# First head pair of an attention and two-MoE kernel: loaded twice and split in place instead of split once and placed by DMA

**Trace summary.** One profiled execution on the slowest core, in us unless ns is written; L12 is line 12 of the kernel. 1 busy time (PEld: TensorE's weight loads), 2 busy tenths in 40 slices (PEclk: granted clock), 3 DMA queues, 4 the chain that ended last, 5 costly groups with the idle time before them and its releaser, 6 DMA issues.

```text
span 864.0 us, 14029 instructions
## 1 busy us (share of the span) xinstructions
PE 830.4 (96%) x4716; PEld 765.4 (89%) x4716; DVE 534.7 (62%) x1102; ACT 436.9 (51%) x838; POOL 286.6 (33%) x367
## 2 busy tenths in 40 slices
PE   3999999999999999999999998999999999999994
PEld 2999999999978888888888887989999999999982
DVE  3899999999975546544554774663646464555520
ACT  1889887988864545544454543342524343342310
POOL 3778788878530000000000033422041322314131
PEclk8999999999999999999999998999999999999998
DMA  8787788777546324333232246374574654646021
GB/s 213 187 228 217 205 227 236 211 210 177 169 128 213 104 97 147 122 96 96 77 98 73 98 162 220 119 250 124 173 230 134 214 160 147 198 133 200 20 72 28
DMA packets 60432, 134.21 MB, mean 155 GB/s; under 512 B 9380, under 2 KB 12708, under 8 KB 60372
## 3 DMA queue, kind: packets, MB, share of 16 engines
q1 hardware_dynamic: 51988, 113.77, 44.4%
q0 software_dynamic: 7568, 18.18, 6.3%
q10 hardware_dynamic: 816, 1.50, 0.8%
HBM read 80.91 MB, written 28.23 MB: 126 GB/s over the span
## 4 chain that ended last, share of the span: by engine, by line
PE 94%; DVE 2%; DMA 1%; ACTq 1%; issue 1%; ACT 0%; POOL 0%; SPq 0%; POOLq 0%; DVEq 0%
PE banks L1168 84%; PE banks L1216 7%; PE banks L1444 1%; PE banks L1424 1%; ACTq L936 1%; DMA k_lm<-bits 1%; DMA k_raw<-in_k_dram 0%; PE banks L1336 0%; DVE xT_l L1561 0%; DVE pT_l L1561 0%; DVE probs L1616 0%; PE banks L1385 0%; DVE o_sum L1853 0%; ACT xT_h L1103 0%; POOL out_dram L885 0%
## 5 line engine op out<-in xcount | busy, mean ns | idle before, releaser
L1168 PE MATMUL banks<-xT_h,experts 128*128 128x400 f32 (+2 forms) x576 | 153.1, 335 | 3.1 <-DVE xT_l L1561 3.1
L1168 PE MATMUL banks<-hT_h,experts 128*128 128x400 f32 (+1 forms) x448 | 116.1, 342 | 0.0
L1168 PEld LDWEIGHTS banks<-xT_h,experts 128*128 128x128 f32 x576 | 106.1, 192 | 4.1 <-DVE xT_l L1561 3.9
L1114 ACT ACTIVATE hT_h<-banks 128x400 fp32r<-128x400 f32 (+2 forms) x64 | 29.7, 465 | 149.8 <-PE banks L1168 149.6
L1616 DVE TENSOR_SCALAR_CACHE_REDUCE probs<-banks 128x768 f32<-128x768 f32 x96 | 91.9, 957 | 21.4 <-PE banks L1168 17.1
L855 POOL DMA_INDIRECT x_sorted<-x_all,sl_lo x12 | 14.1, 1177 | 264.8 <-issue 250.0
L965 ACT CAST pT_h<-banks 128x384 fp32r<-128x384 f32 x192 | 83.2, 485 | 35.0 <-PE banks L1216 34.7
L1561 DVE SCALAR_TENSOR_TENSOR pT_l<-banks,pT_h 128x384 fp32r<-128x384 f32 x192 | 97.1, 547 | 4.0 <-ACT pT_h L965 3.7
L956 ACT ACTIVATE probs<-probs,neg_max 128x768 f32<-128x768 f32 x96 | 91.1, 949 | 16.4 <-DVE probs L1616 15.4
L1168 PE MATMUL banks<-xT_l,experts 128*128 128x400 f32 (+2 forms) x288 | 96.6, 336 | 0.0
L1941 DVE SCALAR_TENSOR_TENSOR hT_l<-banks,hT_h 128x400 fp32r<-128x400 f32 (+2 forms) x64 | 33.5, 523 | 96.9 <-ACT hT_h L1114 96.9
(11 more groups left out here) (241 smaller groups left out, 1843.6 us busy)
## 6 DMA issues: line engine op xcount, KB each, us to landing
stage_all<-in_moe_w_dram SPq DMA_DIRECT2D x64, 512.0 KB, 4.3
wi_raw<-in_moe_w_in_dram SPq DMA_DIRECT2D x48, 256.0 KB, 2.9
wo_raw<-in_moe_w_out_dram SPq DMA_DIRECT2D x48, 256.0 KB, 2.7
x_sorted<-empty_row SPq DMA_DIRECT2D x7, 1548.0 KB, 6.7
xs<-x_sorted SPq DMA_DIRECT2D x14, 403.1 KB
k_hh<-k_pair_h SPq DMA_DIRECT2D x28, 192.0 KB
q_raw<-in_q_dram SPq DMA_DIRECT2D x8, 384.0 KB, 4.9
k_raw<-in_k_dram SPq DMA_DIRECT2D x8, 384.0 KB, 5.5
```

The source lines that it names most:

```text
L1114: nc.scalar.activation(hidden(n)[0], banks[:, n % 2, 0:width(n // ECH)], ACT.Relu).then_inc(h_high, 1)
L1168: ins = mm(o, lhsT, rhs, start=first and n == 0, stop=last and n == len(pairs) - 1)
```

**Old kernel.**

- median of 3 runs: 864.76 us (863.4 to 865.49)
- profiled execution: 866.02 us, span 864.0 us
- busy share of the span: TensorE, weight load, VectorE, ScalarE, GpSimd: 96, 89, 62, 51, 33%
- chain that ended last: TensorE's share: 94%
- mean granted TensorE clock: 0.986

**Reference program.**

```python
q_bits = (np.einsum('bhsd,dk->bhsk', q, proj) > 0)      # k_bits alike
q_bucket = np.sum(q_bits * 2 ** np.arange(6), axis=-1)  # k_bucket alike
mask = q_bucket[:, :, :, None] == k_bucket[:, :, None, :]
scores = np.where(mask, scale * q @ k.T, -1e9)
attn = softmax(scores);  x = attn @ v                   # then x: (1536, 512)
h = x @ w_in
x = (h * np.clip(h + 3, 0, 6) / 6) @ w_out
# then noisy gates, two of 8 experts for each token, relu(x @ w1[e]) @ w2[e], weighted sum
```

**Patch.** The first pair gets tiles of its own, one for each head, and each head is loaded into both partition halves (two DMAs for each of q and k of a head; k of head 0 on ScalarE's queue). ScalarE writes the high parts straight into k_hh and q_hl; VectorE (head 0) and GpSimd (head 1) write the low parts over the halves where the scores read them; GpSimd writes q into q_hm. A hash with a projection that holds its high part in both halves (both_q, both_k, from a third block of the projection input) replaces the common hash of the pair; the signs land in rows 64 to 75, and VectorE writes them straight into k_lm and q_hm. Head 1 is loaded behind head 0, and its two hashes stand in TensorE's order behind the scores of units 1 and 2. Pair 1 and all later ones are handled as before.

```diff
@@ scalar queue: head 0 of k, then the high parts
+            for at in (slice(0, D), slice(D, P)):
+                act.dma_start(first_k[0][at, :], k_in[0, 0:D, :]).then_inc(first_k_loaded[0], 16)
             act.wait_ge(proj_loaded, 16)
+            nc.scalar.copy(both_k, proj_f[:, 2, :]).then_inc(both_high, 1)
+            nc.scalar.activation(both_q, proj_f[:, 2, :], ACT.Copy, scale=-1.0).then_inc(both_high, 1)
+
+            def first_highs(h):
+                act.wait_ge(first_k_loaded[h], 32)
+                nc.scalar.copy(k_hh[0][h], first_k[h]).then_inc(first_k_high, 1)
+                act.wait_ge(first_q_loaded[h], 32)
+                nc.scalar.activation(q_hl[0][h], first_q[h], ACT.Copy, scale=-SCALE).then_inc(first_q_high, 1)
+
+            first_highs(0)
+            act.wait_ge(first_k_bits, 1)
+            nc.scalar.activation(k_lm[0][0][D:KMASK, :], k_lm[0][0][D:KMASK, :].bitcast(FP32), ACT.Copy, scale=BIG) \
+                .then_inc(first_k_spread, 1)
+            first_highs(1)
...
-            act.wait_ge(q_loaded, 16)
-            nc.scalar.activation(q_pair_h, q_raw, ACT.Copy, scale=-SCALE).then_inc(q_high, 1)
-            act.wait_ge(k_loaded, 16)
-            nc.scalar.copy(k_pair_h, k_raw).then_inc(k_high, 1)
-            act.wait_ge(k_high, 1)
-            for h in range(2):
-                for tiles, row, part in ((k_hh, 0, k_pair_h), (k_hh, D, k_pair_h), (k_lm, 0, k_pair_l)):
...
@@ sync queue
-            load_all(0)
-            sp.wait_ge(q_high, 1)
-            first_q(0)
-            first_q(1)
...
+            def load_head(raw, src, h, loaded):
+                for at in (slice(0, D), slice(D, P)):
+                    sp.dma_start(raw[h][at, :], src[0, h * D:(h + 1) * D, :]).then_inc(loaded[h], 16)
+
+            load_head(first_q, q_in, 0, first_q_loaded)
+            sp.wait_ge(first_k_loaded[0], 32)
+            sp.wait_ge(first_q_loaded[0], 32)
+            load_head(first_k, k_in, 1, first_k_loaded)
+            load_head(first_q, q_in, 1, first_q_loaded)
             load(v_raw, v_in, 0, v_loaded)
-            sp.wait_ge(k_split, 1)
+            sp.wait_ge(first_q_low, 1)
+            sp.wait_ge(first_q_copied, 1)
+            sp.wait_ge(first_k_low, 1)
             load_all(1)
@@ gpsimd
+            def first_copy(h):
+                pool.wait_ge(first_q_loaded[h], 32)
+                nc.gpsimd.tensor_scalar(q_hm[0][h][0:D, :], first_q[h][0:D, :], -SCALE, 0.0, ALU.mult, ALU.add) \
+                    .then_inc(first_q_copied, 1)
+
+            def first_scale(h):
+                pool.wait_ge(first_q_copied, h + 1)
+                nc.gpsimd.tensor_scalar(first_q[h][D:P, :], first_q[h][D:P, :], -SCALE, 0.0, ALU.mult, ALU.add) \
+                    .then_inc(q_scaled, 1)
+
+            zero_pads(k_lm[0], pads_zeroed)
+            first_copy(0)
+            zero_pads(q_hm[1], own_pads)
+            zero_pads(k_lm[1], pads_zeroed)
+            first_copy(1)
+            pool.wait_ge(first_k_high, 2)
+            nc.gpsimd.tensor_tensor(k_lm[0][1][0:D, :], first_k[1][0:D, :], k_hh[0][1][0:D, :].bitcast(FP32), ALU.subtract) \
+                .then_inc(k_split, 1)
+            pool.wait_ge(first_q_high, 2)
+            first_scale(1)
+            pool.wait_ge(q_scaled, 1)
+            nc.gpsimd.tensor_tensor(q_hl[0][1][D:P, :], first_q[1][D:P, :], q_hl[0][1][D:P, :].bitcast(FP32), ALU.subtract) \
+                .then_inc(q_split, 1)
...
-            for h in range(2):
-                split_v(h, 0)
+            pool.wait_ge(k_split, 1)
+            pool.wait_ge(q_split, 1)
+            split_v(0, 0)
+            pool.wait_ge(first_v_split, 1)
+            pool.wait_ge(first_k_bits, 2)
+            nc.gpsimd.tensor_tensor(k_lm[0][1][D:KMASK, :], k_lm[0][1][D:KMASK, :].bitcast(FP32),
+                                    big[D:KMASK, :].to_broadcast([2 * NBITS, S]), ALU.mult).then_inc(k_bits_ready, 1)
+            pool.wait_ge(k_bits_ready, 1)
+            split_v(1, 0)
@@ tensor
-            first_hashes()
-            pe.wait_ge(first_placed, 16 * QK_DMAS // 2)
+            first_k_hash(0)
+            first_q_hash(0)
+            pe.wait_ge(first_q_copied, 1)
+            pe.wait_ge(bits_ready, 1)
+            pe.wait_ge(first_k_spread, 1)
             scores(0, 0, 0, 0, True)
...
                             if is_first(m) and g + 1 == RUN:
-                                pe.wait_ge(*placed(0, 1))
+                                pe.wait_ge(first_q_copied, 2)
+                                pe.wait_ge(bits_ready, 2)
+                                pe.wait_ge(k_bits_ready, 1)
                             scores(n + 1, (g + 1) % 2, r2, c2, is_first(m) and g == 0)
+                        if is_first(m) and g == 0:
+                            first_k_hash(1)
+                        if is_first(m) and g == 1:
+                            first_q_hash(1)
...
+            def first_k_hash(h):
+                pe.wait_ge(first_k_high, h + 1)
+                for n, pair in enumerate(((both_k, k_hh[0][h]), (both_k[0:D, :], k_lm[0][h][0:D, :]))):
+                    if n == 1:
+                        pe.wait_ge(*((first_k_low, 1) if h == 0 else (k_split, 1)))
+                    for half in range(2):
+                        ins = mm(banks[:, (TURNED, PVB)[h] + half, 0:HALF], pair[0], pair[1][:, half * HALF:(half + 1) * HALF],
+                                 start=n == 0, stop=n == 1)
+                ins.then_inc(hash_ready, 1)
+
+            def first_q_hash(h):
+                pe.wait_ge(first_q_high, h + 1)
+                pe.wait_ge(*((first_q_low, 1) if h == 0 else (q_split, 1)))
+                if h == 1:
+                    pe.wait_ge(first_k_bits, 2)
+                for half in range(2):
+                    cols = slice(half * HALF, (half + 1) * HALF)
+                    ins = products(banks[:, PVB + half, 0:HALF],
+                                   [(rest_q, q_hl[0][h][0:D, cols]), (both_q, q_hl[0][h][:, cols])])
+                ins.then_inc(first_q_hashed, 1)
@@ vector
+            low_part(rest_q, proj_f[0:D, 2, :], both_q[0:D, :], -1.0).then_inc(both_ready, 1)
+            low_part(both_k[D:P, :], proj_f[D:P, 2, :], both_k[D:P, :]).then_inc(both_ready, 1)
+
+            dve.wait_ge(first_k_high, 1)
+            low_part(k_lm[0][0][0:D, :], first_k[0][0:D, :], k_hh[0][0][0:D, :]).then_inc(first_k_low, 1)
+            dve.wait_ge(first_q_high, 1)
+            low_part(q_hl[0][0][D:P, :], first_q[0][D:P, :], q_hl[0][0][D:P, :], -SCALE).then_inc(first_q_low, 1)
...
+            def first_bits_of_k(h):
+                dve.wait_ge(hash_ready, h + 1)
+                bank = (TURNED, PVB)[h]
+                nc.vector.tensor_scalar(k_lm[0][h][D:KMASK, :].rearrange("p (h n) -> p h n", h=2),
+                                        banks[D:KMASK, bank:bank + 2, 0:HALF], 0.0, wanted[D:KMASK, :],
+                                        ALU.is_gt, ALU.is_equal).then_inc(first_k_bits, 1)
...
+            first_bits_of_k(0)
+            first_bits_of_q(0)
...
                             clamp(n + 1, g + 1, is_first(m) and g < 2)
+                        if is_first(m) and g < 3:
+                            (lambda: first_bits_of_k(1), lambda: first_bits_of_q(1), low_proj)[g]()
```

More of the change, by code:

```diff
@@ L146, in build @@
             bits = sb("bits", [P, S], FP32, phase)
+            both_q = sb("both_q", [P, P], FP32R, phase)
+            both_k = sb("both_k", [P, P], FP32R, phase)
+            rest_q = sb("rest_q", [D, P], FP32R, phase)
+            wanted_q = sb("wanted_q", [P, 1], FP32, phase)
             q_hl, q_hm, k_hh, k_lm = [], [], [], []
@@ L157, in build @@
             o_part = [sb(f"o_part{i}", [P, HALF], FP32, phase) for i in range(2)]
-            proj_f = o_part[0][:, 0:2 * P].rearrange("p (s n) -> p s n", s=2)
+            proj_f = o_part[0].rearrange("p (s n) -> p s n", s=3)
             o_raw = sb("o_raw", [P, HALF], FP32, phase)
@@ L163, in build @@
             empty_row = sb("empty_row", [P, ROW], FP32, phase)
+        with ExitStack() as phase:
+            first_q = [q_raw, sb("first_q", [P, S], FP32, phase)]
+            first_k = [k_raw, sb("first_k", [P, S], FP32, phase)]
         with ExitStack() as phase:
@@ L221, in build @@
         own_pads = sem("own_pads")
-        first_placed = sem("first_placed")
+        first_q_loaded = [sem(f"first_q_loaded{h}") for h in range(2)]
+        first_k_loaded = [sem(f"first_k_loaded{h}") for h in range(2)]
+        both_high = sem("both_high")
+        both_ready = sem("both_ready")
+        first_q_high = sem("first_q_high")
+        first_q_low = sem("first_q_low")
+        first_k_high = sem("first_k_high")
+        first_k_low = sem("first_k_low")
+        first_q_copied = sem("first_q_copied")
+        first_q_hashed = sem("first_q_hashed")
+        first_k_bits = sem("first_k_bits")
+        first_k_spread = sem("first_k_spread")
+        first_v_split = sem("first_v_split")
```

(92 more changed lines are left out.)

**Estimate beforehand.** TensorE, busy nearly without a break from the first scores, was taken as the bound: first scores 9 us earlier, unit 3 5.7, pair 1's hash 4.6, taken as 4.5 kept to the end: 860.2 us, range 857.6 to 862.6.

**Outcome.** New time over old: 1.0032, so close to no change.

| | before | changed |
|---|---|---|
| median | 864.84 us (863.4 to 866.07) | 867.88 us (866.5 to 868.4) |
| ratio, 95% interval | | 1.0032 (1.0021 to 1.0042) |
| the same pair of kernels, timed again | 864.72 us (863.35 to 866.35) | 866.21 us (863.96 to 868.08), 1.0015 (1.0003 to 1.0027) |
| profiled execution, span | 866.02 us, 864.0 us | 866.5 us, 864.7 us |

Slower, by 3.0 us and then by 1.5, where 4.5 less was forecast. So spans are not compared here, only the stretches that the change touches.

A forecast was written before the change was run, and what follows sets the result against it.

The forecast's parts named there:

- 4.5 less: Whole kernel: the gain in us taken from pair 1's hash going 4.6 earlier, kept to the end.
- the first scores: Start of TensorE's work on head 0: claimed at about 10 us instead of 19, with placing DMAs removed.
- an estimate of 2.6: Head 0, between low parts and first scores: hash, two threshold operations and the spread, about 2.6 us.
- The first step that failed: GpSimd's head 1 work: from ScalarE's copy at about 10 us to near 18.3, unit 3 at about 18.5, not 24.22.
- The second step that failed: Pair 1's hash on TensorE: from about 26.5 us, after GpSimd's last subtraction near 26.4; 31.09 before.
- the 4.6 us of lead: At pair 1's hash: start at about 26.5 us instead of 31.09, 4.6 less.
- That TensorE stays full and so keeps the gain: From the first scores to the end: TensorE busy nearly without a break, so the 4.5 us gain is kept.
- The other way that the prediction named: Head 1 late on GpSimd, pair 1's hash unmoved, added operations cost 1 us: 866; no separate chance given.

**Why the prediction was wrong.**

In this part a unit is one block of 128 queries of a head, pair 1 the second pair of heads, and pair 1's hash TensorE's first work on it. The split makes the high and low parts of q, k and v, and the spread multiplies the hash bits of k.

The main cause that the kernel became slower: in the changed kernel GpSimd, which works in program order, starts its row of work 6.5 us earlier than before (13.55 us for 20.04) but has 7.5 us more of it up to the end of pair 1's split (17.3 us for 9.8), so it ends 1.0 us later, at 30.87 for 29.87. TensorE waits for it at unit 3, for the spread of head 1's bits, and again up to 29.77, by way of a VectorE reciprocal that needs a 0.24 us addition which stands in GpSimd's order behind most of pair 1's split (28.73 us, for 27.72 before). So TensorE works 5.7 of the 10 us from 20 to 30, where it worked 9.5 before, and hashes pair 1 0.84 us later (31.93 for 31.09). The 5.2 us won at the first scores are used up there. That GpSimd's time counts was shown by adding to it: with head 1's low parts moved to VectorE the kernel took 866.03 us, and with three useless operations of the same kind then put in their place on GpSimd 869.06.

That there is no gain even without this row has another cause: with the low parts and the spread both on VectorE, GpSimd was through with pair 1 at 26.72 us, yet the hash came at 29.36 and the kernel took 865.14 us, level with before. TensorE then waits for VectorE, which carries the moved work besides its own; it waited for VectorE before the change too, when VectorE worked all of 25 to 30 us. That VectorE is the limit is read from the chains of waits; no run took work from it.

- The first scores were forecast at 10 us, from a load landing near 5 and low parts ready near 7.4 (with a ScalarE pass of 0.84 us and two low parts of 0.96 behind 5, nearer 7.8); they came at 13.74. Head 0 landed at 6.8 (k) and 7.24 (q), for k of the whole pair at 5.64 before. A head goes twice, once into each partition half, so 960 KB with the projection had to arrive for 896 KB before, and from 3 to 5 us the DMA engines moved 230 GB/s at a busy share of 0.97, for 330 GB/s at 0.88 before. The Trainium skill, DMA: Bandwidth & Descriptors, "Rules for kernel authors", advises one transfer over all partitions instead of two to the two halves, because the two serialise on the same engines. The trace is in line with it, with 5.4 us from the issue of the last half of q (192 KB) to its landing, for 3.9 us for all of k (384 KB) before; no run loaded a head another way. From the last low part (9.94) to the first scores it took 3.8 us for an estimate of 2.6: the four matmuls of q's hash came some 0.6 us apart, where head 1's came some 0.36 apart later, and a threshold of 1.02 us stands behind them.
- The first step that failed was the start of GpSimd's row. The prediction let it begin from a ScalarE copy of head 1 at about 10 us and put unit 3 at 18.5 and the end of pair 1's split near 26.4. Head 1's loads are issued only when head 0 has landed, from 7.32 on, in four issues of some 0.55 us each, and the last landed at 13.49; a copy of q of 0.82 us, left out of the sum, then stands in front. Unit 3 came at 22.66. The rest of the row was sized well: from the end of the spread (22.41) to the end of the split 8.5 us, for 8.1 forecast.
- The second step that failed was the last one, that pair 1's hash follows the end of its split by 0.1 us. With both low parts and the spread off GpSimd the split ended at 26.72, close to the 26.4 forecast, and the hash followed 2.64 us later, behind VectorE. In the kernel before, too, TensorE had come to the hash without waiting for GpSimd, 1.22 us after the split's end (31.09 for 29.87). So of the 4.6 us of lead only 1.73 came (29.36 for 31.09), with GpSimd's part of the forecast nearly met.
- Taking out the wait that holds head 1's loads gave 865.14 us, level with before, but no gain: GpSimd then stands behind ScalarE's copy (13.52). Taking both low parts and the spread off GpSimd gave 865.14 as well, and both edits together 865.48. So landing and row are links of one chain, with VectorE behind it. Why the kernel with the low parts and the spread on VectorE isn't faster than before, though in its trace the last pair's hash is 1.1 us ahead (204.06 for 205.16), is not settled: that trace is of an execution 1.5 us shorter than its median.
- That TensorE stays full and so keeps the gain was wrong in 20 to 30 us, where it worked 3.83 and 1.85 us of 5. The idle time can cost twice: in a second trace of the changed kernel the granted clock then fell to half for 3.4 us (a mean of 0.66 from 30 to 35 us) and 14 matmuls took 4.00 us instead of 2.47.
- The other way that the prediction named, 866 us with head 1 late on GpSimd so that pair 1's hash starts where it did, is near to what happened, though TensorE had its full clock from about 18 us on and VectorE wasn't full. As 866 us is 0.14% above before, it fell under "within 0.3%", with a chance of 0.16, where the second measurement (1.0015) lies; the first (1.0032) lies under "slower", with 0.05.
- Where the 1.5 to 3.0 us are: at the last pair's hash the changed kernel is 1.66 us behind in its first trace (206.82 for 205.16) and 2.55 in the second (207.71), the one in which the clock fell. Of the 1.66, 0.84 are there at pair 1's hash, 1.2 at the fourth product with v (39.38 for 38.19), and the rest comes over the other pairs (below). What follows adds nothing to it: the span less that mark is 657.9 and 657.8 us, for 658.8 before, whose trace has a mean granted clock of 0.57 from 532 to 540 us, for 0.80 and 0.79. These are readings of the traces; only the part of GpSimd was tested.

GpSimd's prices held: a 64 x 768 subtraction took 1.82 us on GpSimd and 0.96 on VectorE, a one-input pass 0.82. The Trainium skill, GPSIMD Engine Reference, section 4.1, has two-input operations about twice as slow on GpSimd and one-input ones near VectorE's rate. The trace agrees on the first (1.9 times); for the second it has only unlike shapes, the 0.82 us for 64 x 768 on GpSimd and 0.60 for the spread of 12 x 768 on VectorE.

**What to carry to other kernels.**

An earlier first result is worth only what the next engines down the line can follow: list each in-order engine's whole row up to the point where the steady state begins, with the moment its first input lands, before counting a gain. Then ask which engine the steady work waited for before: a lead that another engine gives is kept only up to that one's pace. An engine that looked idle at the start (13.3 us waiting for v here) has room only until its first input arrives and as long as nobody needs its later work. To see whether an engine's time is on the path, add useless work of the same size in the same place; here it answered more clearly than taking work away, since what is taken away has to go to another engine.

**What the runs showed of the hardware that was not expected.**

TensorE's clock rose at different times in nearly alike kernels: matmuls of 384 columns came 0.17 us apart from about 18 us on in both traces of the changed kernel and in the three variants that hold head 1's loads until head 0 has landed, but only from 26.65 and 27.18 in the two that don't, though TensorE worked 11.8 of the 13 us from 13 to 26 in both; and in the kernel before from 24.2. Until then they came 0.32 apart, which the kernel before has beside a granted clock of 0.58 (20 to 25 us); where the clock column reads 1.00 ahead of the rise, as in the two late traces, this goes by the spacing. Both late traces are of the longest of ten executions, some 3 us above the median, so they don't show whether the kernel or the execution makes the difference. Why it rose late there is not known.

In the changed kernel and in all its variants each half of the hash of a later pair adds about 0.05 us to its unit (from the first matmul of one half to that of the next 3.14 us for 3.09), which over the other pairs adds some 0.5 us: from the hash of pair 2 to that of the last pair 143.16 us for 142.72. The cause was not looked for.

GpSimd's time follows the columns, not the partitions: the spread of 12 x 768 took 1.46 us, the subtraction of 64 x 768 1.82 and that of 128 x 768 also 1.82, that of 128 x 384 1.00. Beside VectorE's low parts it is slower: a 64 x 768 subtraction took 2.52 us while VectorE ran one that took it 1.28 in place of 0.96.
